# An expert's second weights split by two engines for blocks 0 to 4 and by GpSimd for blocks 5 to 7, and the first expert split in the last dense batch

## What was changed

Blocks 0 to 4 of w2 are rounded by ScalarE and subtracted by VectorE; blocks 5 to 7 are rounded and subtracted by GpSimd, after VectorE's last subtraction of the five. Expert 0 is split by ScalarE and VectorE alone: w2 in the last dense batch (its last four subtractions after the routing), w1 in the last chunks of that batch and just after it, and its w2 is loaded ahead of its w1. ScalarE scales both halves of y, after the relu of the first hidden half; VectorE sets only the row numbers. TensorE makes three half blocks (k = 0, 1, 2) of the second hidden half ahead of the transposes of the first, where it made two, and runs 96 transposes whose result is not read ahead of turning the first rows. The loop over the tiles of expert 0 stands apart from that over the other experts.

```diff
+        W1_PIECES = [(half, k) for half in range(2) for k in range(KD)]
...
+        HEAD = 5
+        TAIL = C2 - HEAD
+
+        W2_AT, W1_AT = 3, C1 - 3
...
+                    if last and 1 <= c <= C2 // 2:
+                        load_w2(0, 2 * c - 2)
+                        load_w2(0, 2 * c - 1)
+                    elif last and C2 // 2 < c <= C2 // 2 + KD:
+                        load_w1(0, c - 1 - C2 // 2)
...
+            sp.wait_ge(w1_low, 2 * KD)
             with sp.Fori(0, E - 1) as e:
                 for k in range(KD):
                     sp.wait_ge(w1_low, 2 * KD * e + KD + k + 1)
                     load_w1(e + 1, k)
-                for c in range(C2):
-                    sp.wait_ge(w2_low, C2 * e + c + 1)
+                for c in range(HEAD):
+                    sp.wait_ge(w2_low_head, HEAD * e + c + 1)
+                    load_w2(e + 1, c)
+                for c in range(HEAD, C2):
+                    sp.wait_ge(w2_low_tail, TAIL * e + c - HEAD + 1)
                     load_w2(e + 1, c)
...
             def store_tile(n):
 
-                pool.wait_ge(y_set_act, n + 1)
-                pool.wait_ge(y_set_dve, n + 1)
+                pool.wait_ge(y_set, 2 * n + 2)
+                pool.wait_ge(y_numbers_set, n + 1)
...
+            _, end = tiles_of(pool, 0)
+            with pool.Fori(0, end) as n:
+                store_tile(n)
+            with pool.Fori(1, E) as e:
                 first, end = tiles_of(pool, e)
+
+                pool.wait_ge(w2_low_head, HEAD * e + HEAD)
                 pool.wait_ge(tile_done, first + 1)
-                for c in range(C2):
-                    if c < HALF_C:
-                        pool.wait_ge(w2_high_act, HALF_C * e + c + 1)
-                    else:
-                        pool.wait_ge(w2_high_dve, HALF_C * e + c - HALF_C + 1)
-                    pool.tensor_tensor(w2_lo[c][:], w2_raw[c][:], w2_hi[c][:].bitcast(F32), ALU.subtract).then_inc(w2_low, 1)
+                for c in range(HEAD, C2):
+                    pool.wait_ge(w2_loaded[c], 16 * e + 16)
+                pool.wait_ge(tail_free, e)
+                pool.tensor_tensor(gate[:], gate[:], gate[:], ALU.mult).then_inc(tail_free, 1)
+                for c in range(HEAD, C2):
+                    pool.tensor_copy(w2_hi[c][:], w2_raw[c][:]).then_inc(w2_high_tail, 1)
+                for c in range(HEAD, C2):
+                    pool.wait_ge(w2_high_tail, TAIL * e + c - HEAD + 1)
+                    pool.tensor_tensor(w2_lo[c][:], w2_raw[c][:], w2_hi[c][:].bitcast(F32), ALU.subtract).then_inc(w2_low_tail, 1)
...
+            def high_w1(e, half, k):
+                cols = slice(half * HALF_F, half * HALF_F + HALF_F)
+                act.wait_ge(w1_loaded[k], 16 * e + 16)
+                act.copy(w1_hi[k][:, cols], w1_raw[k][:, cols]).then_inc(w1_high, 1)
+
+            def high_w2(e, c):
+                act.wait_ge(w2_loaded[c], 16 * e + 16)
+                act.copy(w2_hi[c][:], w2_raw[c][:]).then_inc(w2_high_head if c < HEAD else w2_high_tail, 1)
+
+            def first_expert(b, c):
+
+                if W2_AT <= c < W2_AT + C2:
+                    high_w2(0, c - W2_AT)
+                if c >= W1_AT:
+                    act.wait_ge(w_in_low, C1 * b + c + 1)
+                    act.wait_ge(w_out_low, C1 * b + c + 1)
+                    for k in ((0, 1, 2), (3,), (4, 5))[c - W1_AT]:
+                        high_w1(0, 0, k)
+                        high_w1(0, 1, k)
...
-            def scale_half(n):
+            def scale_sums(n):
                 act.wait_ge(tile_done, n + 1)
                 act.wait_ge(y_stored, 16 * n + 16)
-                act.activation(y[:, 0:HALF], banks[:, SUM, 0:HALF], ACT.Copy, scale=scales[:, ds(n, 1)]).then_inc(y_set_act, 1)
+                for j in range(2):
+                    act.activation(y[:, j * HALF:(j + 1) * HALF], banks[:, SUM + j, 0:HALF], ACT.Copy,
+                                   scale=scales[:, ds(n, 1)]).then_inc(y_set, 1)
 
             act.wait_ge(table_set, 4)
             read_turned_rows(0)
             load_rows(1)
-            with act.Fori(0, E) as e:
+            def tile(n):
+                act.wait_ge(up_a_done, n + 2)
+                act.activation(h[:, 0:HALF_F], banks[:, UP_A, 0:HALF_F], ACT.Relu).then_inc(h_a_set, 1)
+                scale_sums(n)
+                act.wait_ge(h_a_turned, n + 1)
+                act.copy(h_hi[:, 0:HALF_C].rearrange("p c n -> p (c n)"), banks[:, H_A, 0:HALF_F]).then_inc(h_a_high, 1)
+                act.wait_ge(up_b_done, n + 2)
+                act.activation(h[:, HALF_F:F2], banks[:, UP_B, 0:HALF_F], ACT.Relu).then_inc(h_b_set, 1)
+                read_turned_rows(n + 1)
+                load_rows(n + 2)
+                act.wait_ge(h_b_turned, n + 1)
+                act.copy(h_hi[:, HALF_C:C2].rearrange("p c n -> p (c n)"), banks[:, H_B, 0:HALF_F]).then_inc(h_b_high, 1)
+
+            _, end = tiles_of(act, 0)
+            with act.Fori(0, end) as n:
+                tile(n)
+            with act.Fori(1, E) as e:
                 first, end = tiles_of(act, e)
-                for half_done, at in ((up_a_done, 0), (up_b_done, HALF_F)):
-                    act.wait_ge(half_done, first + 1)
-                    for k in range(KD):
-                        act.wait_ge(w1_loaded[k], 16 * e + 16)
-                        act.copy(w1_hi[k][:, at:at + HALF_F], w1_raw[k][:, at:at + HALF_F]).then_inc(w1_high, 1)
+                act.wait_ge(up_a_done, first + 1)
+                for k in range(KD):
+                    high_w1(e, 0, k)
+                act.wait_ge(up_b_done, first + 1)
+                for k in range(KD):
+                    high_w1(e, 1, k)
                 act.wait_ge(tile_done, first + 1)
-                for c in range(HALF_C):
-                    act.wait_ge(w2_loaded[c], 16 * e + 16)
-                    act.copy(w2_hi[c][:], w2_raw[c][:]).then_inc(w2_high_act, 1)
+                for c in range(HEAD):
+                    high_w2(e, c)
                 with act.Fori(first, end) as n:
-                    scale_half(n)
-
-                    act.wait_ge(up_a_done, n + 2)
-                    act.activation(h[:, 0:HALF_F], banks[:, UP_A, 0:HALF_F], ACT.Relu).then_inc(h_a_set, 1)
-                    act.wait_ge(h_a_turned, n + 1)
-                    act.copy(h_hi[:, 0:HALF_C].rearrange("p c n -> p (c n)"), banks[:, H_A, 0:HALF_F]).then_inc(h_a_high, 1)
-                    act.wait_ge(up_b_done, n + 2)
-                    act.activation(h[:, HALF_F:F2], banks[:, UP_B, 0:HALF_F], ACT.Relu).then_inc(h_b_set, 1)
-                    read_turned_rows(n + 1)
-                    act.wait_ge(h_b_turned, n + 1)
-                    act.copy(h_hi[:, HALF_C:C2].rearrange("p c n -> p (c n)"), banks[:, H_B, 0:HALF_F]).then_inc(h_b_high, 1)
-                    load_rows(n + 2)
-            scale_half(all_tiles(act))
+                    tile(n)
+            scale_sums(all_tiles(act))
...
+            def low_w1(e, half, k):
+                cols = slice(half * HALF_F, half * HALF_F + HALF_F)
+                if isinstance(e, int):
+                    dve.wait_ge(w1_high, 2 * k + half + 1)
+                else:
+                    dve.wait_ge(w1_high, 2 * KD * e + W1_PIECES.index((half, k)) + 1)
+                dve.tensor_tensor(w1_lo[k][:, cols], w1_raw[k][:, cols], w1_hi[k][:, cols].bitcast(F32),
+                                  ALU.subtract).then_inc(w1_low, 1)
+
+            def low_w2(e, c):
+                if c < HEAD:
+                    dve.wait_ge(w2_high_head, HEAD * e + c + 1)
+                else:
+                    dve.wait_ge(w2_high_tail, TAIL * e + c - HEAD + 1)
+                dve.tensor_tensor(w2_lo[c][:], w2_raw[c][:], w2_hi[c][:].bitcast(F32),
+                                  ALU.subtract).then_inc(w2_low_head if c < HEAD else w2_low_tail, 1)
...
+                    if not more and W2_AT < c <= W2_AT + HALF_C:
+                        low_w2(0, c - W2_AT - 1)
...
+                    dve.wait_ge(up_done, C1 * B)
+                    for half in range(2):
+                        for k in range(KD // 2):
+                            low_w1(0, half, k)
...
+            for half in range(2):
+                for k in range(KD // 2, KD):
+                    low_w1(0, half, k)
...
-            def scale_half(n):
-                dve.wait_ge(tile_done, n + 1)
+            def set_numbers_of(n):
                 dve.wait_ge(y_stored, 16 * n + 16)
                 dve.wait_ge(meta_set, 2 * n + 2)
-                dve.tensor_copy(y_numbers[:], numbers[:, ds(n, 1)])
-                dve.tensor_scalar(y[:, HALF:DM], banks[:, SUM + 1, 0:HALF], scales[:, ds(n, 1)], None, ALU.mult).then_inc(y_set_dve, 1)
-
+                dve.tensor_copy(y_numbers[:], numbers[:, ds(n, 1)]).then_inc(y_numbers_set, 1)
+
+
+            for c in range(HALF_C, C2):
+                low_w2(0, c)
             keep_meta(0)
             low_turned_rows(0)
```

(139 more changed lines are left out.)

## What the kernel has to compute

```python
logits = x @ w_gate                       # x: 1792 x 768, w_gate: 768 x 8
e_idx = np.argmax(logits, axis=1)
gate_w = softmax(logits)[arange(N), e_idx]
eom = 1.0 / (1.0 + np.exp(-(x @ w_output_gate)))
for e in range(8):
    mask = e_idx == e
    h = np.maximum(x[mask] @ w1[e], 0.0)  # w1[e]: 768 x 1024
    ye = h @ w2[e]                        # w2[e]: 1024 x 768
    out[mask] = gate_w[mask, None] * eom[mask, e, None] * ye
```

## Where the time went without the edit

| what | value |
| --- | --- |
| median of 3 runs | 1196.82 us |
| the profiled execution, its own time | 1194.48 us |
| the profiled execution, its span | 1192.8 us |
| TensorE busy in the span | 1122.8 us (94%) |
| VectorE, ScalarE, GpSimd busy | 646.7, 607.4, 511.1 us |
| share of the chain that ended last: TensorE / GpSimd | 78% / 8% |
| GpSimd's 64 subtractions of w2, mean of one | 2155 ns (shortest 1812, longest 4372) |
| VectorE's 12 subtractions of w1, expert 5, from 1062.37 us | 7.31 us |
| the same twelve of expert 3, from 953.54 us, beside GpSimd's own subtractions | 17.16 us |
| TensorE idle ahead of 829.58 us, between routing and the first rows | 13.61 us |

### Profiler output for the unedited kernel

One profiled execution on the slowest core, in us unless ns is written; L12 is line 12 of the kernel. 1 busy time (PEld: TensorE's weight loads), 2 busy tenths in 40 slices (PEclk: granted clock), 3 DMA queues, 4 the chain that ended last, 5 costly groups with the idle time before them and its releaser, 6 DMA issues.

```text
span 1192.8 us, 17668 instructions
## 1 busy us (share of the span) xinstructions
PE 1122.8 (94%) x5480; PEld 940.1 (79%) x5481; DVE 646.7 (54%) x1025; ACT 607.4 (51%) x991; POOL 511.1 (43%) x374
## 2 busy tenths in 40 slices
PE   4999999999999999999999999993999969999997
PEld 3666666666799999999999999993788857988786
DVE  6888888888355546454645542324441584242441
ACT  5888888887444435544444424322451534242451
POOL 6444555453445324453444422231642476014642
PEclk9999999999999999999999999997899989999999
DMA  2243222223233323325233434512653577125611
GB/s 71 62 125 85 57 58 58 58 58 106 91 107 122 112 80 107 106 82 177 79 106 106 152 133 171 189 56 74 225 188 115 186 275 248 52 92 199 237 40 53
DMA packets 118695, 140.14 MB, mean 117 GB/s; under 512 B 30739, under 2 KB 90643, under 8 KB 118656
## 3 DMA queue, kind: packets, MB, share of 16 engines
q1 hardware_dynamic: 113264, 120.81, 31.3%
q0 software_dynamic: 2800, 11.71, 2.6%
q10 hardware_dynamic: 2592, 7.12, 1.8%
HBM read 124.74 MB, written 16.17 MB: 118 GB/s over the span
## 4 chain that ended last, share of the span: by engine, by line
PE 78%; POOL 8%; DVE 5%; issue 3%; ACT 2%; ACTq 1%; DMA 1%; SPq 0%; POOLq 0%; DVEq 0%
PE banks L1217 12%; POOL w_lo L619 7%; PE banks L1313 7%; PE banks L1320 7%; PE banks L1317 7%; PE banks L1254 7%; PE banks L1256 7%; PE banks L1255 7%; PE banks L1378 5%; PE banks L1179 3%; PE banks L1202 3%; PE banks L1203 3%; ACT w_hi L831 2%; PE banks L1365 2%; PE banks L1367 2%
## 5 line engine op out<-in xcount | busy, mean ns | idle before, releaser
L551 POOL TENSOR_TENSOR wout_lo<-w_raw,wout_hi 128x768 fp32r<-128x768 f32 x64 | 119.2, 1863 | 269.1 <-ACT wout_hi L722 262.9
L619 POOL TENSOR_TENSOR w_lo<-w_raw,w_hi 128x768 fp32r<-128x768 f32 x64 | 135.8, 2155 | 118.0 <-ACT w_hi L835 115.7
L1217 PE MATMUL banks<-prob,v_ones 112*128 112x448 f32 x384 | 167.9, 541 | 0.7 <-ACT even_raw L669 0.7
L938 DVE TENSOR_TENSOR g_raw<-g_raw 128x448 f32<-128x448 f32 x64 | 53.7, 839 | 167.9 <-ACT g_raw L732 167.9
L1313 PE MATMUL banks<-g_hi,wout_lo 128*128 128x448 f32 x384 | 144.0, 375 | 0.0
L1254 PE MATMUL banks<-xhi,win_lo 128*128 128x448 f32 (+1 forms) x384 | 141.0, 367 | 1.1 <-DVE logits L981 1.1
L1317 PE MATMUL banks<-g_lo,wout_hi 128*128 128x448 f32 x384 | 141.9, 369 | 0.0
L1320 PE MATMUL banks<-g_hi,wout_hi 128*128 128x448 f32 x384 | 141.8, 369 | 0.0
L1255 PE MATMUL banks<-xlo,win_hi 128*128 128x448 f32 (+1 forms) x384 | 140.4, 366 | 0.0
L1256 PE MATMUL banks<-xhi,win_hi 128*128 128x448 f32 (+1 forms) x384 | 140.3, 365 | 0.0
L510 POOL TENSOR_TENSOR rrms<-msq,neg_half 112x8 f32<-112x8 f32 x48 | 78.6, 1638 | 127.4 <-DVE msq L872 127.2
(11 more groups left out here) (169 smaller groups left out, 2312.7 us busy)
## 6 DMA issues: line engine op xcount, KB each, us to landing
w_raw<-in_moe_w_in_dram SPq DMA_DIRECT2D x64, 384.0 KB, 4.0
w_raw<-in_moe_w_out_dram SPq DMA_DIRECT2D x64, 384.0 KB, 4.5
w_raw<-in_moe_w_dram SPq DMA_DIRECT2D x48, 512.0 KB, 5.9
w_raw<-in_moe_w_dram SPq DMA_DIRECT2D x64, 384.0 KB, 4.5
xrow<-sorted_rows ACTq DMA_DIRECT2D x18, 386.0 KB, 3.1
qk_raw<-in_q_dram SPq DMA_DIRECT2D x48, 112.0 KB, 2.3
qk_raw<-in_k_dram SPq DMA_DIRECT2D x48, 112.0 KB, 2.2
v_ones<-in_v_dram SPq DMA_DIRECT2D x48, 112.0 KB, 2.5
```

The costliest lines, as they stand in the source:

```text
L551: pool.tensor_tensor(wout_lo[c % 2][:], w_raw[c % RAW][:, 1], wout_hi[c % 2][:].bitcast(F32), ALU.subtract).then_inc(w_out_low, 1)
L619: pool.tensor_tensor(w2_lo[c][:], w2_raw[c][:], w2_hi[c][:].bitcast(F32), ALU.subtract).then_inc(w2_low, 1)
L1217: mm = pe.matmul(weigh, v_ones[r][:, t], prob[m % 3][:, t], start=(t == 0), stop=(t == TB - 1))
```

## On the chip

New time over old: 0.9687, so faster.

The kernel takes 1158.93 us (median of 4 runs, 1158.84 to 1159.52) against 1196.67 us before; the ratio is 0.9687, with a 95% interval of 0.967 to 0.9703.

The account below looks back on a forecast made before the run. Between experts the kernel was taken to be bound by the splitting of the next weights, in w2 by GpSimd, not by TensorE. Gains of 11 + 9 + 8 less 2.5 gave 25.5 us: 1171 us, range 1161 to 1182.

Parts of the forecast that it names:

- a shorter wait for h stays: First tile of experts 1, 4, 5, 6 and 7: TensorE's wait for h was expected to remain, only shorter; no separate size.
- the five experts 1, 4, 5, 6 and 7: In each, the last down block waits for GpSimd, which would end about 2.2 us earlier: 11 us gained.
- GpSimd's tail: End of w2's split: three copies and three subtractions replace eight subtractions, so GpSimd ends about 2.2 us earlier.
- Experts 2 and 3: One tile each: GpSimd's work runs into VectorE's of the next; holding GpSimd back saves 9 of 13.9 us.
- Expert 0: Tile 0, its weights split ahead, needs 18.2 us plus about 1.8 us for splitting its rows: 8 us less.
- The costs: Extra ScalarE and VectorE work in the last dense batch, about 2 us; last y scaled by one engine, 0.5 us.
- The way to slower: Transposes at 0.255 us each delay tile 0 by 11 us, GpSimd's copies take 4.4 us: 1223 us; slower, chance 0.06.

## Review

### Why the prediction was wrong

The direction was right and the gain too small: 25.5 us forecast, 37.7 measured (1158.93 us, outside 1161 to 1182). The main cause of the measured time is that two things which held up the first tile of every expert from 1 to 7 went together: the wait for the split of w2, which GpSimd did last, and the wait of TensorE for ScalarE's relu, which stood behind the rounding of the weights. With both put back as they were, and only the early splitting of expert 0 and the unread transposes kept, the kernel took 1188.8 us, 29.9 us more than the changed one; with only the order within a tile put back 1171.5 us; with only the split of w2 put back 1182.4 us.

- **The step that failed: "a shorter wait for h stays".** The prediction took TensorE's wait for the relu as left over, and gave the five experts 1, 4, 5, 6 and 7 2.2 us each, 11 us. They gave 18.4 us, 3.7 each. The change also moved three things in the order of a tile, and the prediction priced none of them: ScalarE issues the load of rows ahead of its last rounding of h, so that it starts on the next expert's weights 4.2 us ahead of TensorE's first tile and not 3.2 (expert 5); the relu goes ahead of the scaling of y, which takes 0.57 us; and TensorE has a third half block, 0.7 us, to do ahead of it. With all of that put back and the new split kept, TensorE waited 2.21 us for the relu in expert 5 and the kernel took 1171.5 us. The wait was then not shorter than the 1.49 us of before but longer, since ScalarE rounds a fifth block of w2 (0.7 us) ahead of the relu, and the five experts gained 6.3 us and not 11. So that 1171.5 us is close to the 1171 forecast is in part luck: the prediction was one for a kernel without the new order, with terms that were off both ways. The new order gave the other 12.5 us. With only the row load put back it was 1164.8 us, so that move is about half of it.
- **GpSimd's tail was mis-sized, and little hung on it.** A copy was estimated at somewhat over half of 2.1 us; three took 2.36 us, 0.79 each, and three subtractions 5.45 us, 1.82 each. Counted from ScalarE's first rounding of w1, GpSimd ended 3.4 us earlier than before (20.7 us and not 24.1) where 2.2 were forecast. It ended 16.6 us into the tile, and the last down block begins 17.4 us into it; by the forecast it would have come some 0.3 us too late (an estimate, 16.6 + 1.2 - 17.4). The Trainium skill ("GPSIMD Engine Reference", 4.1 Engine selection) calls GpSimd about twice as slow as VectorE for two inputs and roughly at line rate for one. The trace agrees on the first, with 1.82 us on GpSimd and 0.88 us on VectorE (4.42 us for five); a copy of one input took GpSimd 0.79 us, where VectorE's took 0.49 us in the kernel before.
- **Experts 2 and 3: the mechanism held in the main, the size was low.** The prediction held that GpSimd's work of expert 2 ran into VectorE's of expert 3 and slowed both, and that 9 of 13.9 us would go. The two experts together gave 13.0 us. With w2 split as before, VectorE's twelve subtractions of expert 3 took 18.75 us, in the changed kernel 8.55 us, and alone they take 7.3. It left out two things. VectorE, once slowed, was still at work when GpSimd began on the blocks of expert 3 itself, so the larger part of the overlap was within one expert. And TensorE's wait of 4.67 us for VectorE's h_lo in expert 3 was followed by a granted clock of 0.50 (976 to 980 us in the kernel before), some 1.7 us more by estimate; in the changed kernel the wait is 0.28 us and the clock stays at 1.00. The two tiles are now within 1 and 1.7 us of an undisturbed one. With the old order but the new split they took 41.2 us against 51.5 with both old: 10.3 us are the split's, close to the 9 forecast, and the remaining 2.2 the order's.
- **Why the two engines slow each other.** The Trainium skill ("GPSIMD Engine Reference", 8. Key points) says that GpSimd shares its interfaces to SBUF with VectorE, with contention when VectorE's instruction has two SBUF inputs. This case shows the slowing in both directions (0.61 to 1.56 us on VectorE, 1.8 to 2.26 us on GpSimd), and not what makes it.
- **Expert 0: 8 us forecast, 4.5 measured.** Splitting its weights ahead took away the wait for them, as forecast. But the prediction took tile 0 for an undisturbed one, 18.2 us, with the unread transposes bringing up the clock. It took 19.9 us, the granted clock at 0.5 again from 836 to 838 us, and the first rows came 2.5 us later than before, since the products of the gate ran longer at the granted clock 0.5. That lateness varies between kernels alike up to there: with the split of w2 and the order both put back, start and expert 0 together gained 5.8 us in the trace, and the medians differ by 7.2 us from before. Without the transposes the kernel took 1160.2 us, not told apart from 1158.9, and by the trace they are worth 0.9 us.
- **The costs: 2.5 us forecast, about 0.5 measured.** The splitting of expert 0 fitted into idle time of ScalarE and VectorE in the last dense batch, whose last matmul began 0.2 us later (between 0.1 us earlier and 1.2 us later in the kernels with parts put back), and the end of the program lost 0.3 us.
- **The way to slower did not come.** The transposes ran in 10.67 us, 0.11 each and not 0.25, and GpSimd's copies in 0.79 us and not 4.4.

### What to carry to other kernels

When a diff moves instructions within an engine's order as well as work between engines, price each move: ask which engine is the next to wait once the first wait is gone, and what its releaser has ahead of it in its queue. When one engine meets two waits in the same stage and their releasers do not depend on each other, the parts of a change are worth more together (29.9 us here) than each of them alone (17.4 and 6.4 us), so a forecast that takes away the one and leaves the other says little of the change that takes both. Where GpSimd and VectorE share the making of split operands, give GpSimd whole blocks with a one-input operation among them, and start it when VectorE is done; here the two were changed together, and only their sum was measured.

### What the runs showed of the hardware

- GpSimd and VectorE, both subtracting two SBUF tensors: VectorE's 128x512 went from 0.61 to 1.56 us (18.75 us for twelve), GpSimd's 128x768 from 1.8 to 2.26 us (9.02 us for four). VectorE loses the larger share. VectorE's copy of 128x768, 0.49 us alone (1.95 us for four), took 1.3 us (5.18 us for four) beside GpSimd.
- TensorE's granted clock fell while TensorE was at work. In the changed kernel, after a gap of 0.70 us, the 48 small products of the gate (128x16) and the transposes behind them kept it busy from 806.6 us on, and the granted clock still went from 1.00 to 0.50 at about 808 us (0.60 in the window from 808 to 810), while before the change, with the same gap, it fell at about 811 us (0.71 from 810 to 812). The same 48 products took 7.55 us after and 5.19 before. Tile 0 began between 832.96 and 836.50 us in the traces of kernels that are the same up to there or nearly so, so some 3 us of this stretch are not the change's.
- After a wait of 4.67 us the clock fell too: in expert 3 before the change it was 1.00 from 972 to 974 us, 0.50 from 976 to 980 and 1.00 again from 982 us on.
- In tile 0 of the changed kernel the clock fell from 0.93 (834 to 836 us) to 0.50 (836 to 838 us), after 96 transposes in a row and two short gaps (1.20 and 1.94 us), and was back at 1.00 from 840 us on. What sets the moment wasn't tried.
